# Complex-decay attention: the carry's small products moved from GpSimd to VectorE, its transposes later in the step

### Which function is being tuned?

```python
mag = np.sqrt(a_re * a_re + a_im * a_im)
scale = np.minimum(mag, 0.999) / (mag + 1e-06)
a_re_n, a_im_n = (a_re * scale, a_im * scale)
for t in range(S):                       # B, H, S, D = 4, 8, 768, 48
    ar, ai = (a_re_n[:, :, t, :, None], a_im_n[:, :, t, :, None])
    new_re = ar * S_re - ai * S_im
    new_im = ar * S_im + ai * S_re
    kv = np.einsum('bhd,bhe->bhde', k[:, :, t], v[:, :, t])
    S_re, S_im = (new_re + kv, new_im)
    y[:, :, t] = np.einsum('bhd,bhde->bhe', q[:, :, t], S_re)
```

### What does the change do?

The three products of `carry` are issued by VectorE: for unit 1 in step 0, for unit 2 in step 2, for the others in the steps of kind k = 2 (in which ScalarE computes the sines). `carry_turn` moves, in the steps of kind k = 0, from the start of the step to behind the angle sums, and waits for the state's sum and not for its product; the state's product `carry_on` moves in those steps behind the query products. In step 2 the first `wrap` comes ahead of the query products and ScalarE copies three of the four transposed groups ahead of a table load and a logarithm. In the steps of kind 2 `wrap` and `lowest` trade places.

```diff
--- before.py
+++ after.py
@@ -191,33 +191,15 @@
                 pool.tensor_tensor(krot[par][:, :, 1, :], heads_of(k_c), heads_of(sin[w % 2][:, r]), ALU.mult)\
                     .then_inc(k_rotated, 1)
 
-            def carry(w):
-                rows = LEN[w] - no_carry(w)
-                pool.wait_ge(ge_in, ge_count(w + 1))
-                if w > 1:
-                    pool.wait_ge(g_tr, w - 1)
-                pool.tensor_tensor(g_mid[0:rows], g_rows[0:rows, 0], g_rows[0:rows, 1], ALU.mult).then_inc(g_prod, 1)
-                pool.wait_ge(g_exp, w)
-                pool.wait_ge(g_prod, w)
-                for part in range(2):
-                    op = pool.tensor_tensor(g_both[0:rows, :, part], heads_of(g_mid[0:rows]), heads_of(g_rows[0:rows, 2]),
-                                            ALU.mult)
-                op.then_inc(g_pre, 1)
-
             square(2)
             rotate_k(0)
             rotate_k(1)
             for n in range(NT):
                 k, w = phase(n)
-                if n == 0:
-                    carry(1)
-                if n != 1 and k == 2 and w < NU:
-                    carry(w)
                 if n + 2 < NT:
                     rotate_k(n + 2)
                 if n == 1:
                     square(3)
-                    carry(2)
                 if k == 1 and n and w + 1 < NU:
                     square(w + 1)
 
@@ -450,9 +432,9 @@
                 elif n == 2:
                     result(1)
                     angle(3)
+                    evacuate_three(3)
                     act.preload_act_table_set(LOG_EXP)
                     log_tan(3)
-                    evacuate_three(3)
                     log_norm(3)
                     evacuate_last(3)
                     columns(2)
@@ -544,6 +526,19 @@
                 dve.wait_ge(th_round, n + 1)
                 dve.tensor_tensor(frac[w % 2][:, r], sums_of(n), turns[n % 2][:], ALU.subtract).then_inc(th_frac, 1)
 
+            def carry(w):
+                rows = LEN[w] - no_carry(w)
+                dve.wait_ge(ge_in, ge_count(w + 1))
+                if w > 1:
+                    dve.wait_ge(g_tr, w - 1)
+                dve.tensor_tensor(g_mid[0:rows], g_rows[0:rows, 0], g_rows[0:rows, 1], ALU.mult).then_inc(g_prod, 1)
+                dve.wait_ge(g_exp, w)
+                dve.wait_ge(g_prod, w)
+                for part in range(2):
+                    op = dve.tensor_tensor(g_both[0:rows, :, part], heads_of(g_mid[0:rows]), heads_of(g_rows[0:rows, 2]),
+                                           ALU.mult)
+                op.then_inc(g_pre, 1)
+
             def decay_qk(n):
                 par, (w, r) = n % 2, place(n)
                 dve.wait_ge(qk_in[par], 16 * (n // 2 + 1))
@@ -630,6 +625,7 @@
                     log_mag(2)
                     wrap(4)
                     add_kv(0)
+                    carry(1)
                     rotate_q(2)
                     wrap(5)
                     log_ratio(2)
@@ -645,9 +641,10 @@
                 elif n == 2:
                     mask(2)
                     add_kv(2)
+                    wrap(s)
                     rotate_q(4)
+                    carry(2)
                     log_mag(3)
-                    wrap(s)
                     wrap(s + 1)
                     log_ratio(3)
                     carry_on(2)
@@ -656,10 +653,14 @@
                     if w < NU:
                         log_mag(w)
                         wrap(s + 1)
-                    advance(n)
+                    if n % NC < CK:
+                        add_kv(n)
                     rotate_q(n + 2)
                     if w < NU:
                         wrap(s + 2)
+                    if n % NC < CK:
+                        carry_on(n)
+                    if w < NU:
                         log_ratio(w)
                 elif k == 1:
                     mask(n)
@@ -675,9 +676,11 @@
                     mask(n)
                     advance(n)
                     rotate_q(n + 2)
+                    if w < NU:
+                        carry(w)
                     if w + 1 < NU:
+                        wrap(START[w + 1])
                         lowest(w + 1)
-                        wrap(START[w + 1])
 
         @block.tensor
         def _(pe):
@@ -742,9 +745,6 @@
                 k, w = phase(n)
                 s = START[w] if w < NU else NT
                 more = n + 1 < NT
-                if k == 0 and n > 2 and w - 1 < NU:
-                    pe.wait_ge(state_ok, kv_index(n))
-                    carry_turn(w - 1)
                 for hh in range(2):
                     pe.wait_ge(qk_ok, n * 4 + 2 * hh + 2)
                     if n:
@@ -788,6 +788,9 @@
                     angle_sums(s + 2)
                 elif k == 1 and w < NU:
                     log_sums(s + 1)
+                if k == 0 and n > 2 and w - 1 < NU:
+                    pe.wait_ge(kv_read, kv_index(n) + (c < CK))
+                    carry_turn(w - 1)
                 if c:
                     pe.wait_ge(state_ok, b * CK + c)
                 if n:
```

### What does the profiler show before the change?

The page is one execution under the profiler, slowest core; times in us unless marked ns, Lnnn a source line. Parts: engine busy times, 40 slices in busy tenths (PEclk is TensorE's granted clock), DMA queues, the critical chain, the costliest instruction groups (busy, mean ns, idle before and its releaser), DMA issues. The chain is left out here.

```text
span 913.3 us, 15020 instructions
## 1 busy us (share of the span) xinstructions
PE 843.6 (92%) x5783; PEld 785.2 (86%) x5783; DVE 583.3 (64%) x833; ACT 528.1 (58%) x807; POOL 154.9 (17%) x165
## 2 busy tenths in 40 slices
PE   5779999999997659999996999999999999999998
PEld 4657778777885659999995989999999999999998
DVE  5685888889653766778852666556555555656453
ACT  7784878877543215555623556555555555555554
POOL 2542355334320022223230000000000000000000
PEclk8997999999998779999997999999999999999999
DMA  4331343412306045576622220000000000000000
GB/s 159 135 123 36 105 158 105 131 53 64 120 19 226 1 149 210 214 274 243 243 67 72 63 68 27 27 27 23 30 1 27 27 27 27 27 27 1 27 1 26
DMA packets 27237, 77.35 MB, mean 85 GB/s; under 512 B 3624, under 2 KB 16224, under 8 KB 25120
## 3 DMA queue, kind: packets, MB, share of 16 engines
q1 hardware_dynamic: 24864, 69.33, 22.4%
q0 software_dynamic: 2304, 7.08, 2.3%
HBM read 63.71 MB, written 12.59 MB: 84 GB/s over the span
## 5 line engine op out<-in xcount | busy, mean ns | idle before, releaser
L1746 DVE SCALAR_TENSOR_TENSOR tb<-tb,ps_ffn 128x384 f32<-128x384 f32 x128 | 65.2, 551 | 112.0 <-ACT tb L1695 112.0
L1774 PE MATMUL ps_ffn<-x_hi,w_ffn_hi 128*128 128x384 f32 x384 | 131.6, 343 | 4.5 <-DVE tb L1746 3.0
L1774 PE MATMUL ps_ffn<-w_ffn_hi,g_hi 128*128 128x384 f32 x384 | 132.0, 344 | 0.9 <-DVE g_lo L1754 0.9
L1776 PE MATMUL ps_ffn<-x_hi,w_ffn_lo 128*128 128x384 f32 x384 | 130.3, 339 | 0.0
L1775 PE MATMUL ps_ffn<-x_lo,w_ffn_hi 128*128 128x384 f32 x384 | 130.1, 339 | 0.0
L1776 PE MATMUL ps_ffn<-w_ffn_hi,g_lo 128*128 128x384 f32 x384 | 129.7, 338 | 0.0
L1775 PE MATMUL ps_ffn<-w_ffn_lo,g_hi 128*128 128x384 f32 x384 | 129.5, 337 | 0.0
L1691 ACT ACTIVATE tb<-tb 128x768 f32<-128x768 f32 x64 | 54.1, 846 | 90.9 <-DVE tb L1740 90.9
L1754 DVE TENSOR_TENSOR g_lo<-tb,g_hi 128x768 fp32r<-128x768 f32 x64 | 61.3, 958 | 58.4 <-ACT g_hi L1702 58.4
L1702 ACT ACTIVATE g_hi<-tb 128x768 fp32r<-128x768 f32 x64 | 54.2, 847 | 69.5 <-DVE tb L1746 69.5
L1774 PEld LDWEIGHTS ps_ffn<-x_hi,w_ffn_hi 128*128 128x128 f32 x384 | 72.6, 189 | 7.7 <-DVE tb L1746 5.4
(11 more groups left out here) (217 smaller groups left out, 1837.0 us busy)
## 6 DMA issues: line engine op xcount, KB each, us to landing
w_raw<-w_in SPq DMA_DIRECT2D x16, 1536.0 KB, 6.4
qk<-qk_in SPq DMA_DIRECT2D x24, 384.0 KB, 3.3
v<-v_in SPq DMA_DIRECT2D x24, 192.0 KB, 3.4
x_all<-x_sb SPq DMA_DIRECT2D x4, 1152.0 KB, 4.6
xg<-x_all SPq DMA_DIRECT2D x24, 192.0 KB, 2.8
out<-ob SPq DMA_DIRECT2D x24, 192.0 KB, 1.9
re<-a_re_in SPq DMA_DIRECT2D x7, 576.0 KB, 3.9
im<-a_im_in SPq DMA_DIRECT2D x7, 576.0 KB, 4.9
```

Of the source, the lines that this page charges most:

```text
L1746: dve.scalar_tensor_tensor(t[:, f], t[:, f], 1.0, psH[j % 2][:, f], ALU.subtract, ALU.mult)\
L1774: pe.matmul(out_ap, l_hi, r_hi, start=start, stop=False)
L1776: return pe.matmul(out_ap, l_lo, r_hi, start=False, stop=stop)
```

### What were the times without the change?

| | before |
|---|---|
| median time | 912.6 us |
| time of the profiled execution | 915.05 us |
| its span | 913.3 us |
| PE busy | 843.6 us (92%) |
| DVE busy | 583.3 us (64%) |
| ACT busy | 528.1 us (58%) |
| POOL busy | 154.9 us (17%) |
| granted TensorE clock, mean of the span | 0.959 |

### What was expected?

TensorE was taken to have little slack, idling in steady-step transposes and chunk 2. Terms -1.5 -0.5 +1.5 -3 = -3.5 us, less about 2 for the clock, pulled back toward the former time: 908.8 us, range 904.5 to 914.

### What happened to the run time?

Change in run time: -0.25%.

The change makes the kernel faster by about 2 us: 910.94 us (median of 20 runs, 909.16 to 912.51) against 913.22 us before (median of 20 runs, 909.84 to 916.06). The ratio is 0.9975, with a 95% interval of 0.9965 to 0.9985. The kernel before spreads over 6 us and the changed one over 3.

The account below looks back on a forecast made before the run.

Parts of the forecast that it names:

- the side with 0.68: Whole kernel: faster by over 0.2%, chance 0.68; within 0.2% had 0.17 and slower 0.15.
- 2 us won: Steady steps: gain from removing the transposes' three waits for GpSimd, 2.4 us in all.
- 0.5 lost: Steady steps: cost left of VectorE's added carry products, at most 1.7 us each time, after gaps take most.
- the gaps ahead of the masks: Steady steps: gaps ahead of VectorE's masks, with products freed of GpSimd, take most of the added carry work.
- The carry in chunk 0: Chunk 0: VectorE goes into the mask without a pause, so carry 1 costs about 1.5 us, lasting into chunk 2.
- The 3.27 us wait for the first remainder: Chunk 2: TensorE's wait before line 710, the first remainder coming late; forecast to go.
- Net some 3 us: Chunk 2: gain from the 3.3 us wait and about 1.5 us on line 560, less new waits.
- ScalarE's last copy: Chunk 2: still stands behind ScalarE's logarithm of the norm, one reason the gain was put at net some 3 us.
- an even chance: Chunk 2: TensorE still idles, only later, so the clock's fall is as likely as not to come again.
- The 4 us for its staying away: Chunk 2: another 4 us won if the clock's fall stays away.
- "-0.5": Second term of the sum -1.5 -0.5 +1.5 -3 = -3.5 us; the prediction does not say what it stands for.
- the 2 us set down for half a chance on the clock: Sum: about 2 us more taken off for the even chance that chunk 2's clock does not fall.

### Why was the prediction right in its direction, and short in its reasons?

The main cause of the measured outcome is step 20, the last step that begins with the carry's transposes. Before, TensorE stood still 1.39 us there for GpSimd's products, its clock then fell to 0.50 (1.2 GHz) for about 7 us, and the step took 12.73 us; after, the transposes come later in the step, nothing waits, the clock stays at 1.00 and the step takes 8.07 us. With that move made in this step alone, the kernel took 906.25 us against 912.18 (ratio 0.9941, interval 0.9919 to 0.9963); with this step alone put back in the changed kernel, it took 916.31 us against 912.12 (ratio 1.0037, interval 1.0014 to 1.0060). The timed runs agree: their mean granted clock was 0.9685 with the move in this step alone, and 0.9646 in those of before on the same chip, a difference that one such fall would make.

- **The total.** 908.8 us was forecast from 912.6, 3.8 us less; measured were 910.94 us, and 2.3 us less than the 913.22 us of before. The time lies in the range, and the side with 0.68 (faster by over 0.2%) came by the median, 0.25%; the interval reaches from 0.15 to 0.35%.
- **The waits for GpSimd: right place, mis-sized.** The prediction took the three waits for GpSimd's products (2.4 us) at their own length, "2 us won", and tied the clock to chunk 2 alone. One of the three, 1.39 us long, was followed by a fall that the prediction put at nothing, and was worth 4.66 us in the profile. When the wait was filled with throwaway matmuls, so that the transposes came even 0.9 us later, the step took 10.45 us with the clock at 1.00, and the kernel 910.14 us against 912.12: the fall, and not the wait, was the larger part.
- **The carries on VectorE in the steady steps: under-priced.** "0.5 lost" stood for all of them; steps 5 to 17 lost 1.76 us in the pair. Three things were mis-sized. The first product took 1.35 us in most carries and not the 0.56 us of a free 128x384 operation, because it runs against GpSimd's key products (in the one at 243.17 us, GpSimd was at its own until 244.10 us); the whole of one carry took 2.4 us (243.17 to about 245.6 us), not 1.7. And the gaps ahead of the masks did not hold it: in step 11 TensorE waited 1.47 us for a remainder that had come late, 0.20 us before. And little was freed of GpSimd: of VectorE's 24 query products at line 560 only two had taken over 0.56 us before, 3.11 us in chunk 2 and 1.18 us in step 10. How much of the loss is the carries' own stays open, since an execution with all carries on GpSimd, the one with throwaway matmuls in step 20's wait, took 11.17 us in step 11 as well (11.05 in the changed kernel, 9.78 before). With all eight carries back on GpSimd, the changed kernel took 907.46 us (ratio to before 0.9954, interval 0.9931 to 0.9976); that this is faster than the change (0.9965 to 0.9985) is likely and not shown.
- **The carry in chunk 0: the size came, the reason is not shown.** 1.5 us were forecast and 1.51 measured in the pair. But the changed kernel had its clock at 0.62 over those 4.5 us. In three executions with the clock at 0.62 there the stretch took 7.23 to 7.44 us, two of them with the carry on GpSimd; in five with the clock at 1.00 it took 5.86 or 5.87 us, one of them with the carry on VectorE. So in this stretch the 1.5 us are the clock's. What the carry does show is a later log ratio (VectorE, line 517): in the execution with the carry on VectorE and a full clock in step 0, TensorE waited 0.98 us for it in step 1, then 0.83 us for the state, and its clock fell there.
- **Chunk 2: the mechanism was right, its size is not shown.** The 3.27 us wait for the first remainder went, VectorE's query product fell from 3.11 to 0.56 us, and VectorE first waited for the sums (1.90 us), all as forecast. "Net some 3 us" stands against 2.41 us in the pair, of which only 0.38 us lie in step 2. There the gain went into a wait that the prediction did not name: TensorE now waited 2.60 us for the products, now VectorE's, and then 1.27 us for ScalarE's last copy, which it did name. With the products back on GpSimd, step 2 took 14.77 us and not 16.34. The other 2.03 us lie in step 3 and depend on how long the fall lasts: in four executions with the former code in chunk 2, steps 2 and 3 took 28.86 to 33.12 us. With the reordering of chunk 2 alone, the timed runs can't be told from before (910.24 us against 912.18, interval 0.9966 to 1.0015).
- **The clock in chunk 2: an even chance, and it fell.** It fell again in the profile of the changed kernel, and in those of all six experiments. The 4 us for its staying away did not come.
- **The sum.** The "-0.5" in it has no term: two won and half lost is the -1.5 alone, and it seems that the half was put in a second time, with the wrong sign. Without it the sum is -3.0 us.

So the total came near partly by luck. In the pair of profiles step 20 gave 4.66 - 1.39 = 3.3 us more than its wait, the other steady steps came out 1.8 us slower where 0.5 was forecast, chunk 2 gave 0.6 us less, and the 2 us set down for half a chance on the clock did not come. The prediction was right in direction and range, not in what it said the gain was made of: the step that failed is the pricing of a wait at its own length, with no fall of the clock behind it.

On TensorE's clock, page "TensorE: Matmul & The Clock Gate" of the Trainium skill (Part 1: The HAM clock gate, "What's actually happening") says that K, the share of clock pulses passed, is one of two values only, half or full rate, and that the ramp differs from run to run of the same kernel. This case agrees: a stretch's PEclk was 1.00 or about 0.50, with values between only where a fall lies within the stretch, and the stretch of step 0 came out at 5.87 and at 7.23 us, step 1 at 11.60 and at 15.69 us, and step 3 at 16.40 and at 12.75 us, each time with the same code in both.

### What carries over to other kernels?

Before a wait of TensorE is priced at its length, look at the granted clock in the 10 us behind it: a 1.39 us wait cost 4.66 us here, and a filler that cost more delay than the wait gave 2 us back. When work is moved to another engine to remove a wait, first try moving the consumer later: the move of the transposes in one step was enough, and the moved products made a new 2.60 us wait elsewhere. Where falls of the clock come and go, one profile a kernel is one draw; take the sizes of single steps from it and the verdict from many timed runs.

### What did the runs show of the hardware that was not expected?

**VectorE's product of two SBUF operands took up to 3.11 us instead of 0.56 beside GpSimd's.** The same 128x384 product (line 560 before) took 0.56 us in most steps, 1.18 us in step 10 and 3.11 us in step 2. In step 2 it began at 60.61 us, while GpSimd was at its two small products (59.54 to 62.34 us). What followed, from the timeline of before:

```profile
62.31 0.99 POOL L190 TENSOR_TENSOR krot<-qk,cos 128x384 f32<-128x384 f32 x1
63.27 1.30 POOL L191 TENSOR_TENSOR krot<-qk,sin 128x384 f32<-128x384 f32 x1
63.64 1.35 DVE L561 TENSOR_TENSOR qrot<-qk,sin 128x384 f32<-128x384 f32 x1
```

VectorE's product ended at 63.72 us, 0.42 us after GpSimd's next instruction (line 190) had ended at 63.30 us, so it stood through more than one of GpSimd's, though GpSimd's small products have only 3 rows; VectorE's next one then took 1.35 us beside GpSimd's 1.30. In the execution with the wait filled, whose steady steps are those of before, the same product took 3.10 us in step 10, and step 11 took 11.17 us instead of 9.78. After the change the small products bear it, now on VectorE (min, median and max in ns):

```profile
L534 DVE TENSOR_TENSOR g_mid<-g_rows x8: 533/1346/1358, 40.1 to 243.2; 2x384 f32<-2x384 f32 x4, 3x384 f32<-3x384 f32 x4
```

0.53 us is the one in step 0, when GpSimd was idle. Page "SBUF — State Buffer" of the Trainium skill (Terms) calls the port pair that the two engines share "Lock-allocated, exclusive, held for the full instruction"; the 3.11 us next to 0.56 us agree with it.

**Neither engine gains much from few rows.** GpSimd's product of 2 rows of 384 took 0.99 us when undisturbed (median of g_both before 1.14 us), its product of 128 rows 0.99 to 1.00 us. VectorE's took 0.53 us for 2 rows and 0.56 us for 128.

**A fall does not follow every wait.** TensorE idled 2.21 us at the start of step 20 in one execution and kept its clock; in another it idled 1.39 us there and lost it. So the length of the last wait alone does not decide it. What else does was not tested.
